# Loading a 96-row input as full 128-partition transfers in a fused spectral and feed-forward kernel

## Chip, cores and metric

The kernel runs on one core of one Trainium2 chip. The metric is the device time of one execution in microseconds, the median of several runs. All arithmetic is fp32; large products are split into rounded high and low parts.

## What is computed

```python
X = np.fft.rfft(x, axis=1)                  # x: 2 x 3008 x 256
Yr = Xr @ w_r - Xi @ w_i + b_r
Yi = Xr @ w_i + Xi @ w_r + b_i
Yr, Yi = soft_threshold(Yr, 0.01), soft_threshold(Yi, 0.01)
y = np.fft.irfft(Yr + 1j * Yi, n=3008, axis=1).reshape(6016, 256)
h = y @ moe_w_in                            # 256 x 2048
y = (h * np.cos(h)) @ moe_w_out             # 2048 x 256
h = y @ moe2_w_in
out = (h * np.clip(h + 3, 0, 6) / 6) @ moe2_w_out
```

## The kernel before

The DFT of length 3008 = 47 x 64 is done in two steps. In the first (`dft1`, L556 to L575), the 47 points of each residue class lie on partitions, sequence 0 on partitions 0 to 46 and sequence 1 on 64 to 110, in the tile `xt`; row 47 of each is zero. The 256 channels are cut in 2 halves (`DC`) of 16 rounds (`ROUNDS`) of 8 channels (`RCH`), and one round is 8 x 2 x 2 = 32 small multiplications of 47x64 by 47x48 fp32 (L563), which the profile shows as 64 matmul records and as many weight loads. Each round fills two PSUM banks, which ScalarE (L858) and VectorE (L1211) copy to the tile `u`. TensorE is ahead of these copies by at most four rounds.

The second stage (`dft2` L587, `mix` L599 to L615, inverse L633) works on 24 pairs of frequencies and needs all 16 rounds of `u`, the tables `f`, the mixing weights `wh` and `wl` and the constants `consts`. The split of the mixing weights stands between rounds: VectorE forms one sum behind round 9 (L1214), ScalarE the high part behind round 11 (L898), and GpSimd then the low part (L1494). Then come the last step of the inverse DFT (L648) and the two feed-forward layers (L677 to L741), which take most of the time. Ahead of everything TensorE does 7 passes on zeros (L555, 14 records).

All large transfers are issued by SP in the order in which they stand in the program (L405 to L453). x is laid out by the host as [sequence, 48 rows, 16 rounds, 4 KB], so that a row of a transfer of n rounds is n x 4 KB long and rows lie 64 KB apart in DRAM. `X_RANGES` cuts the 16 rounds into 8 ranges, and each range is loaded by two transfers, one for each sequence, into partitions 0 to 47 and 64 to 111 (L408). A semaphore for each range counts 16 for each transfer, and TensorE waits for 32 ahead of the range's first round. Among the ranges stand `w_mix` (L420), the first part of the tables `f` (L414) and `consts` (L423); behind them the other parts of the tables (L414, L416), two small pad transfers within DRAM (L447), the first feed-forward weights (L430) and `c2s` (L452). SP waits for the pads and then, for each pair of frequencies, issues the store of a result (L438), the load of an earlier one (L443) and one more chunk of weights.

```python
X_RANGES = ((0, 1), (1, 2), (2, 4), (4, 7), (7, 10), (10, 13), (13, 15), (15, 16))
F_SPLIT, F_PARTS = 19, ((0, 2), (2, 10), (10, 19), (19, 24))
```

Of the kernel before, what the change touches and what calls it, by code (L numbers as in the profile page):

```python
# [28 lines left out]
BATCH, SEQ, DIM, FF = 2, 3008, 256, 2048  # L29
LAM = 0.01  # L30
P = 128
N1, N2 = 47, 64
K1 = (N1 + 1) // 2
DC = DIM // P
ROWS = N1 + 1
IDLE_PASSES = 7
ROUNDS, RCH = 16, P // 16
X_RANGES = ((0, 1), (1, 2), (2, 4), (4, 7), (7, 10), (10, 13), (13, 15), (15, 16))
F_SPLIT, F_PARTS = 19, ((0, 2), (2, 10), (10, 19), (19, 24))
TOKENS = BATCH * SEQ  # L40
HALF = K1
GROUP = 5
# [35 lines left out]
def mixer_program(nc, x, w_mix, cst, c1, f, c2, w_ff, out):  # L78
# [7 lines left out]
    with ctx:  # L86
# [34 lines left out]
        xt = early.place("xt", [P, ROUNDS, DC, RCH, N2], fp32)  # L121
# [104 lines left out]
        def sem(name):  # L226
            return ctx.enter_context(nc.semaphore(name))

        w_in, consts_in, c1_in, idle_set = sem("w_in"), sem("consts_in"), sem("c1_in"), sem("idle_set")
        x_in = [sem(f"x_in{i}") for i in range(len(X_RANGES))]  # L230
        f_in = [sem(f"f_in{i}") for i in range(len(F_PARTS))]
# [171 lines left out]
        def _(sp):  # L403

            def load_x(i):  # L405
                at = slice(*X_RANGES[i])
                for b in range(BATCH):
                    sp.dma_start(xt[b * N2:b * N2 + ROWS, at, :, :, :], x[b, :, at, :, :, :]).then_inc(x_in[i], 16)  # L408

            def load_f(i):  # L410
                first, last = F_PARTS[i]
                if last <= F_SPLIT:
                    at = 0 if first == 0 else first + 1
                    sp.dma_start(f1[:, at:last + 1, :, :], f[:, at:last + 1, :, :]).then_inc(f_in[i], 16)  # L414
                else:
                    sp.dma_start(f2[:, :, :, :], f[:, 1 + F_SPLIT:, :, :]).then_inc(f_in[i], 16)  # L416

            for i in range(5):
                load_x(i)
            sp.dma_start(wraw[:, 0:2, :, :], w_mix).then_inc(w_in, 16)  # L420
            load_x(5)
            load_f(0)
            sp.dma_start(consts[:, :], cst).then_inc(consts_in, 16)  # L423
            for i in range(6, len(X_RANGES)):
                load_x(i)
            for i in range(1, len(F_PARTS)):
                load_f(i)

# [123 lines left out]
        def _(pe):  # L552
# [5 lines left out]
            def dft1(t):  # L558
                for n in range(RCH):
                    for b in range(BATCH):  # L560
                        rows = slice(b * N2, b * N2 + N1)
                        for c in range(DC):
                            mm = pe.matmul(bank[c * N2:(c + 1) * N2, 2 * (t % 4) + b, n * 2 * K1:(n + 1) * 2 * K1],  # L563
                                           xt[rows, t, c, n, :], c1s[rows, :], start=True, stop=True)
                            if n == RCH - 1:
                                mm.then_inc(dft1_done[b], 1)

            for t in range(ROUNDS):
                for i, (first, last) in enumerate(X_RANGES):
                    if t == first:  # L570
                        pe.wait_ge(x_in[i], 2 * 16)
                if t >= 4:
                    pe.wait_ge(u_act, t - 3)
                    pe.wait_ge(u_dve, t - 3)
                dft1(t)  # L575
# [1224 lines left out]
```

## Time and profile before

| | us |
|---|---|
| median of 3 runs | 1164.45 (1162.8 to 1166.9) |
| the profiled execution | 1164.18 |
| its span | 1162.4 |
| TensorE busy | 1127.7 (97%) |
| ScalarE / VectorE / GpSimd busy | 856.9 / 795.9 / 773.1 |
| first start and last end of the first DFT's matmuls | 5.13 to 60.8 |

The span is the time from the first to the last instruction of the profiled execution; some 2 us lie around it. The busy time of an engine is an average over all stages, so the page's 40 slices and the windows of single stretches say more about one stage. The chain of waits follows the work that ended last back to the start.

### The profile page before, as it was taken

What the parts mean: (1) busy time and instruction counts of PE and PEld (TensorE: products, weight loads), DVE (VectorE), ACT (ScalarE), POOL (GpSimd) and SP (SyncE); (2) the same over time, 40 slices, a digit from 0 to 9 for tenths busy, and PEclk for the clock granted to TensorE, in tenths of its full rate; (3) what the DMA queues carried; (4) which work ended last, traced back from release to release, by engine and by line L of the source; (5) the groups of instructions that cost most, each with busy time, mean ns of one, the idle gap of its engine ahead of it and who ended that gap; (6) DMA issues with size and microseconds to landing.
All of it is one profiled execution on the core that took longest, in us unless ns stands there. A gap on an engine that the chain in (4) does not pass through costs nothing.

```text
span 1162.4 us, 19018 instructions
## 1 busy us (share of the span) xinstructions
PE 1127.7 (97%) x6694; PEld 963.7 (83%) x6694; DVE 795.9 (68%) x1128; ACT 856.9 (74%) x1471; POOL 773.1 (67%) x645
## 2 busy tenths in 40 slices
PE   4589999999999999999999999999999999999998
PEld 4589999988888888888888888888888888888898
DVE  1159875788888888888888887756455556555544
ACT  1157767778888888888888988767667667677665
POOL 0136667895876867858758999956657657557444
PEclk9999999999999999999999999999999999999999
DMA  9716446301001011010021130010100100100000
GB/s 173 205 45 194 138 138 218 127 14 56 1 28 46 1 37 37 1 37 37 1 73 55 55 109 1 7 67 1 37 37 2 55 19 1 69 1 1 37 1 32
DMA packets 37605, 63.70 MB, mean 55 GB/s; under 512 B 3320, under 2 KB 20184, under 8 KB 37032
## 3 DMA queue, kind: packets, MB, share of 16 engines
q1 hardware_dynamic: 37368, 62.47, 17.6%
q8 instruction: 54, 0.88, 0.3%
q14 instruction: 39, 0.32, 0.1%
q10 hardware_dynamic: 144, 0.02, 0.0%
HBM read 38.10 MB, written 24.48 MB: 54 GB/s over the span
## 4 chain that ended last, share of the span: by engine, by line
PE 95%; issue 2%; DMA 1%; DVE 1%; ACT 0%; POOL 0%; SPq 0%; DVEq 0%
PE banks L741 41%; PE banks L719 36%; PE banks L677 3%; PE banks L697 3%; PE banks L587 2%; PE banks L563 2%; PE banks L648 2%; PE banks L633 1%; PE banks L612 1%; PE banks L613 1%; PE banks L615 1%; PE banks L599 1%; DMA xt<-in_x 1%; PE banks L603 0%; PE banks L600 0%
## 5 line engine op out<-in xcount | busy, mean ns | idle before, releaser
L1605 POOL TENSOR_TENSOR gb_lo<-gb,gbh 128x512 fp32r<-128x512 f32 (+1 forms) x352 | 467.0, 1337 | 262.3 <-ACT gbh L1100 259.7
L741 PE MATMUL banks<-gb_lo,w1h 128*128 128x512 f32 (+1 forms) x704 | 272.4, 387 | 0.0
L741 PE MATMUL banks<-gbh,w_lo 128*128 128x512 f32 (+1 forms) x704 | 272.4, 387 | 0.0
L741 PE MATMUL banks<-gbh,w1h 128*128 128x512 f32 (+1 forms) x704 | 272.4, 387 | 0.0
L1100 ACT ACTIVATE gbh<-gb 128x512 fp32r<-128x512 f32 (+1 forms) x352 | 218.8, 622 | 72.1 <-DVE gb L1341 59.1
L1341 DVE SCALAR_TENSOR_TENSOR gb<-gb,banks 128x512 f32<-128x512 f32 (+1 forms) x144 | 96.9, 673 | 134.4 <-ACT gb L1093 134.4
L741 PEld LDWEIGHTS banks<-gbh,w1h 128*128 128x128 f32 x704 | 132.1, 188 | 26.0
L741 PEld LDWEIGHTS banks<-gbh,w_lo 128*128 128x128 f32 x704 | 132.2, 188 | 25.9
L741 PEld LDWEIGHTS banks<-gb_lo,w1h 128*128 128x128 f32 x704 | 132.1, 188 | 25.8
L1087 ACT ACTIVATE gb<-gb,half_pi 128x512 f32<-128x512 f32 x160 | 115.2, 720 | 33.7 <-DVE gb L1328 33.1
L719 PE MATMUL banks<-th,sh 128*128 128x512 f32 (+1 forms) x352 | 136.4, 388 | 0.0
L719 PE MATMUL banks<-t_lo,sh 128*128 128x512 f32 (+1 forms) x352 | 136.2, 387 | 0.0
L719 PE MATMUL banks<-th,s_lo 128*128 128x512 f32 (+1 forms) x352 | 136.2, 387 | 0.0
L1306 DVE TENSOR_TENSOR banks<-banks,u 128x512 f32<-128x512 f32 (+1 forms) x88 | 61.0, 693 | 65.7 <-PE banks L719 59.9
L719 PE MATMUL banks<-th,w_lo 128*128 128x512 f32 (+1 forms) x264 | 102.2, 387 | 0.0
L719 PE MATMUL banks<-th,w1h 128*128 128x512 f32 (+1 forms) x264 | 102.2, 387 | 0.0
L719 PE MATMUL banks<-t_lo,w1h 128*128 128x512 f32 (+1 forms) x264 | 102.1, 387 | 0.0
L1580 POOL TENSOR_TENSOR t_lo<-t,th 128x512 fp32r<-128x512 f32 (+1 forms) x74 | 102.1, 1381 | 0.0
L1093 ACT ACTIVATE gb<-banks,three 128x512 f32<-128x512 f32 (+1 forms) x144 | 96.7, 672 | 0.9 <-DVE banks L1306 0.9
L1335 DVE TENSOR_TENSOR gb<-banks,gb 128x512 f32<-128x512 f32 x120 | 82.4, 687 | 19.3 <-ACT gb L1087 19.0
L1328 DVE SCALAR_TENSOR_TENSOR gb<-gb,banks 128x512 f32<-128x512 int32 x120 | 81.7, 681 | 9.5 <-ACT gb L1081 9.5
L1050 ACT ACTIVATE u<-banks 128x512 f32<-128x512 f32 (+1 forms) x88 | 51.6, 586 | 43.9 <-PE banks L719 43.9
(135 smaller groups left out, 2135.0 us busy)
## 6 DMA issues: line engine op xcount, KB each, us to landing
t<-x_spill SPq DMA_DIRECT2D x20, 512.0 KB, 4.8
w<-in_w_ff SPq DMA_DIRECT2D x32, 256.0 KB, 3.6
v<-y_spill SPq DMA_DIRECT2D x24, 260.0 KB
y_spill<-y SPq DMA_DIRECT2D x24, 256.0 KB, 2.2
x_spill<-yt SPq DMA_DIRECT2D x10, 512.0 KB, 3.5
out_y<-yt SPq DMA_DIRECT2D x10, 512.0 KB, 3.6
x_spill<-xs SPq DMA_DIRECT2D x10, 470.0 KB, 3.5
xt<-in_x SPq DMA_DIRECT2D x6, 576.0 KB, 20.1
```

Of the source, the lines that this page charges most:

```text
L719: mm = pe.matmul(bank[:, to, 0:w], up_block(whole, sums, p, a), x[q % 2][:, b, 0:w], start=(start and n == 0), stop=(n == 2), skip_group_c ...
L741: mm = pe.matmul(bank[:, y_bank(tile) + c, 0:w], wt[:, at:at + P], a[:, 0:w], start=(p == 0 and e == 0 and n == 0), stop=(p == PAIRS - 1 a ...
L1050: act.activation(u1[:, 0:w], bank[:, x_bank(s), 0:w], ACT.Copy).then_inc(u1_done, 1)
L1087: act.activation(gb[n % RING_G][:, :], gb[n % RING_G][:, :], ACT.Sin, bias=half_pi[:, :], scale=-1.0).then_inc(b_cos, 1)
L1093: act.activation(gb[n % RING_G][:, 0:w], h_block(s, i), ACT.Relu, bias=three[:, :]).then_inc(b_ramp, 1)
L1100: act.activation(gbh[n % RING_H][:, 0:w], gb[n % RING_G][:, 0:w], ACT.Copy).then_inc(b_gh, 1)
L1306: dve.tensor_tensor(bank[:, BANK2, 0:w], bank[:, BANK2, 0:w], u1[:, 0:w], ALU.add).then_inc(c11_done, 1)
L1328: dve.scalar_tensor_tensor(out=g[:, :], in0=g[:, :].bitcast(i32), scalar=-2.0 * math.pi, in1=h_block(s, i), op0=ALU.mult, op1=ALU.add).the ...
L1335: dve.tensor_tensor(g[:, :], h_block(s, i), g[:, :], ALU.mult).then_inc(b_g, 1)
L1341: dve.scalar_tensor_tensor(out=g[:, 0:w], in0=g[:, 0:w], scalar=6.0, in1=h_block(s, i), op0=ALU.min, op1=ALU.mult).then_inc(b_g, 1)
L1580: pool.tensor_tensor(tl[q % 2][:, b, 0:w], tf[q % 2][:, b, 0:w], th[q % 2][:, b, 0:w].bitcast(fp32), ALU.subtract).then_inc(t_lo, 1)
L1605: pool.tensor_tensor(gbl[n % RING_G][:, 0:w], gb[n % RING_G][:, 0:w], gbh[n % RING_H][:, 0:w].bitcast(fp32), ALU.subtract).then_inc(b_gl, 1)
```

## The change

Each sequence of x is padded to 64 rows by the host, with zeros, so that a transfer covers all 128 partitions, and one transfer loads a range for both sequences. There are 9 ranges in place of 8, cut differently; `w_mix` stands behind the fourth range, the first part of the tables ahead of the last two, and `consts` behind all of x. The first part of the tables takes 4 pairs' worth in place of 2, the second as much less. TensorE waits for 16 in place of 32. The arithmetic is the same.

```diff
-ROWS = N1 + 1
-X_RANGES = ((0, 1), (1, 2), (2, 4), (4, 7), (7, 10), (10, 13), (13, 15), (15, 16))
-F_SPLIT, F_PARTS = 19, ((0, 2), (2, 10), (10, 19), (19, 24))
+X_RANGES = ((0, 1), (1, 2), (2, 4), (4, 6), (6, 9), (9, 12), (12, 14), (14, 15), (15, 16))
+F_SPLIT, F_PARTS = 19, ((0, 4), (4, 10), (10, 19), (19, 24))
...
             def load_x(i):
                 at = slice(*X_RANGES[i])
-                for b in range(BATCH):
-                    sp.dma_start(xt[b * N2:b * N2 + ROWS, at, :, :, :], x[b, :, at, :, :, :]).then_inc(x_in[i], 16)
+                sp.dma_start(xt[:, at, :, :, :], x[:, at, :, :, :]).then_inc(x_in[i], 16)
...
-            for i in range(5):
+            for i in range(4):
                 load_x(i)
             sp.dma_start(wraw[:, 0:2, :, :], w_mix).then_inc(w_in, 16)
-            load_x(5)
+            for i in range(4, 7):
+                load_x(i)
             load_f(0)
+            for i in range(7, len(X_RANGES)):
+                load_x(i)
             sp.dma_start(consts[:, :], cst).then_inc(consts_in, 16)
-            for i in range(6, len(X_RANGES)):
-                load_x(i)
             for i in range(1, len(F_PARTS)):
                 load_f(i)
...
-                        pe.wait_ge(x_in[i], 2 * 16)
+                        pe.wait_ge(x_in[i], 16)
...
-    xd = np.zeros((BATCH, ROWS, ROUNDS, DC, RCH, N2), x.dtype)
+    xd = np.zeros((BATCH, N2, ROUNDS, DC, RCH, N2), x.dtype)
     xd[:, 0:N1] = x[:, n, :].reshape(BATCH, N1, N2, DC, ROUNDS, RCH).transpose(0, 1, 4, 3, 5, 2)
+    xd = xd.reshape(P, ROUNDS, DC, RCH, N2)
```

## Rows read from the trace of the kernel before

**Rows 1.** The page's 40 slices: TensorE, DMA engines, GB/s.

```profile
PE   4589999999999999999999999999999999999998
...
DMA  9716446301001011010021130010100100100000
GB/s 173 205 45 194 138 138 218 127 14 56 1 28 46 1 37 37 1 37 37 1 73 55 55 109 1 7 67 1 37 37 2 55 19 1 69 1 1 37 1 32
```

**Rows 2.** Waits, 0 to 61 us: total us, times, longest.

```profile
PE banks L563 <- issue: 23.5, 5, 6.8
PE banks L563 <- DMA xt<-in_x: 3.3, 2, 2.7
```

**Rows 3.** TensorE timeline, 0 to 62 us: start, length, records, idle before.

```profile
5.13 3.78 PE L563 MATMUL banks<-c1s,xt 47*64 47x48 f32 x128 [0.59 <-DMA xt<-in_x]
11.58 2.47 PE L563 MATMUL banks<-c1s,xt 47*64 47x48 f32 x81 [2.66 <-DMA xt<-in_x]
18.61 3.66 PE L563 MATMUL banks<-c1s,xt 47*64 47x48 f32 x127 [4.56 <-issue]
29.12 3.66 PE L563 MATMUL banks<-c1s,xt 47*64 47x48 f32 x127 [6.85 <-issue]
38.82 3.66 PE L563 MATMUL banks<-c1s,xt 47*64 47x48 f32 x127 [6.04 <-issue]
47.43 3.66 PE L563 MATMUL banks<-c1s,xt 47*64 47x48 f32 x127 [4.95 <-issue]
52.22 8.55 PE L563 MATMUL banks<-c1s,xt 47*64 47x48 f32 x307 [1.12 <-issue]
```

**Rows 4.** Queue 8, quarter microseconds from 15.50, 26.25, 35.75, 44.75, 49.50, 53.25.

```profile
q8 instruction: 1, 0.02, 39.0%
q8 instruction: 1, 0.02, 26.9%
q8 instruction: 1, 0.02, 26.6%
q8 instruction: 1, 0.02, 27.6%
q8 instruction: 1, 0.02, 29.9%
q8 instruction: 1, 0.02, 24.1%
```

**Rows 5.** Windows: engines' busy times; last are granted clock, DMA share, GB/s.

```profile
16.00:18.00 2.00, 0.00 (x0) 0.00 (x0) 0.00 (x0) 0.00 (x0) 0.00 (x0) 1.00 1.05 166
18.00:20.00 2.00, 1.39 (x52) 1.40 (x56) 0.00 (x0) 0.00 (x0) 0.00 (x0) 1.00 0.99 154
20.00:22.00 2.00, 2.00 (x87) 2.00 (x79) 0.60 (x2) 0.62 (x2) 0.00 (x0) 1.00 0.95 154
46.00:48.00 2.00, 0.57 (x20) 0.57 (x24) 0.00 (x0) 0.00 (x0) 0.00 (x0) 1.00 1.02 393
48.00:50.00 2.00, 2.00 (x85) 2.00 (x84) 0.80 (x2) 0.49 (x1) 0.00 (x0) 1.00 1.08 391
```

**Rows 6.** Windows of the first transfers of x.

```profile
2.00:2.50 0.50, 0.50 (x4) 0.50 (x4) 0.00 (x0) 0.49 (x2) 0.00 (x0) 1.00 0.87 267
2.50:3.00 0.50, 0.50 (x4) 0.50 (x4) 0.00 (x0) 0.15 (x1) 0.00 (x0) 1.00 1.19 319
```

**Rows 7.** SP's queue, timeline: the first and last issues of x.

```profile
0.73 4.63 SPq L408 DMA_DIRECT2D xt<-in_x  x10
...
7.75 1.83 SPq L408 DMA_DIRECT2D xt<-in_x  x4
```

**Rows 8.** Issues, us to landing: the last of x (at 9.16); a lone 512 KB.

```profile
xt<-in_x SPq DMA_DIRECT2D x1, 192.0 KB, 36.0
...
x<-x_spill SPq DMA_DIRECT2D x1, 512.0 KB, 4.2
```

**Rows 9.** TensorE timeline, 60 to 90 us: the second stage's L587.

```profile
61.50 2.08 PE L587 MATMUL banks<-f,u 64*128 64x128 f32 x16 [0.73 <-ACT u L858]
65.77 2.08 PE L587 MATMUL banks<-f,u 64*128 64x128 f32 x16 [2.19 <-DVE xrl L1223]
71.91 1.17 PE L587 MATMUL banks<-f,u 64*128 64x128 f32 x16
...
79.65 1.16 PE L587 MATMUL banks<-f,u 64*128 64x128 f32 x16
```

## The prediction

> **What bounds the kernel now.** I read the page's slices first. TensorE is busy at nine tenths or more in all but the first two of 40 slices of 29 us, and there the 16 DMA engines are at 9 and 7 tenths while 173 and 205 GB/s move [rows 1]. So the part that the change touches is the first 61 us, and everything behind it is a chain of TensorE work: whatever the first part gives back moves the end by the same amount, as long as nothing behind it needs a transfer that comes later than now.
>
> The obvious reading is that TensorE waits for x. The waits of the first 61 us say otherwise: its matmuls (L563) waited 3.3 us for transfers of x and 23.5 us, in five pieces, for "issue", which is time for which the profile shows no releaser [rows 2]. The timeline of TensorE shows the shape of it: 128 and 81 records, then four bursts of 127, then 307 without a break [rows 3]. One round of the first DFT is 64 records (32 multiplications, two records each), so 81 ends 17 records into round 3, whose data had landed with that of round 2. A stop in mid-round is no wait for x. A burst of 128 records is 256 instructions, since each has its weight load, and queue 8, "instruction", carries one packet of 0.02 MB for each burst, at 15.50, 26.25, 35.75, 44.75 and 49.50 us [rows 4]; TensorE starts again 3.1, 2.9, 3.1, 2.7 and 2.7 us after them [rows 3, 4]. I read this as: TensorE gets its program in blocks of 256 instructions through the same DMA engines that carry the data, and the next block is asked for when the one before it begins. The packet then came 7.64 us (18.61 to 26.25), 6.63, 5.93, 2.07 and, with the engines idle, 1.03 us (52.22 to 53.25) later [rows 3, 4].
>
> What makes the packet slow is the transfer of x. While only x moves, the engines show 0.95 to 1.05 busy at 166, 154 and 154 GB/s, mean 158; from 46 to 50 us, mostly with 128-partition transfers of the tables and weights in flight, just as busy, at 393 and 391 [rows 5]. There the packet took 2.07 us. So a transfer of 48 rows keeps the engines occupied at 40% of what they can carry, and the block waits behind it.
>
> **The change part by part.**
> 1. *Padding.* A round of x grows from 384 to 512 KB: 16 rounds from 6.29 to 8.39 MB. At 158 GB/s the old x costs 39.8 us. At 392 GB/s the new one costs 21.4 us, 1.34 us a round. The x rows keep their distance in DRAM (64 KB), and the trace has no transfer that is both 128 rows high and so spaced. Bounds: 158 (the rate hangs on the rows' place in DRAM and not on their number) and 393. Nearest is the stretch from 2.5 to 3.0 us, x alone with the two halves of three single rounds in flight: 319 GB/s at the same spacing [rows 6]. It is too high for the first bound, so I take 392. The Trainium skill ("DMA: Bandwidth & Descriptors", Bandwidth) puts the limit of a load from HBM at about 358 GB/s for a core; an estimate from that page would end the sum below 0.9 us later (1148.2). The rows show 391 and 393 moving, so the measurement decides.
> 2. *Nine transfers in place of 16.* Each issue takes some 0.42 us on SP [rows 7]; seven fewer are 3 us of a queue that is ahead of the data by 15 us or more. Worth nothing; its cover is that backlog. The first transfer is now one of 512 KB; the trace's lone transfer of that size lands in 4.2 us [rows 8], so at 4.9 us against a start of 5.13 now. Nothing again.
> 3. *Other cuts and order.* x ranges of at most 3 rounds as now; w_mix goes ahead of round 6, consts behind x, the first table part grows from 192 to 320 KB. The last x lands at 4.9 + 15 x 1.34 + 1.34 (w_mix) + 0.84 (table) = 27.2 us; now it lands at 9.16 + 36.0 = 45.2 [rows 7, 8]. Then 3.70 MB are left (consts, three table parts, pads, six weight chunks, c2s), 9.4 us: the engines are loaded until about 36 us. The tables and consts are there by 33 us, before the second stage asks for them.
> 4. *The wait on x counts 16 in place of 32*: nothing.
>
> **The sum.** The first stop comes 209 = 81 + 128 records in, so the first block boundary is at record 81, at 5.13 + 81 x 0.0286 = 7.4 us (0.0286 = 3.66/128). Its packet came at 15.5, 8.1 us later [rows 4]. While x moves I scale the packet's delay by the rate, 158/392 = 0.40: 3.2 us for the first and 3.1 for those behind it, plus 2.9 from packet to start. Between the two measured ends (2.07 us behind short rows at full rate, 7.64 behind x now) that is nearer to the lower, since the load in rows 5 differs in row length too. Behind x, with the load of the rows at 48 us, the period is the measured 4.8 us (47.43 to 52.22) [rows 3].
> Restarts: 13.5, 19.5, 25.5, 30.3, 35.1 us, in place of 18.61, 29.12, 38.82, 47.43, 52.22. The data is ahead of them: the last x at 27.2. From the fifth restart the remaining records take 8.55 us as now, with the engines nearly idle. The first DFT ends at 43.7 in place of 60.8 us: **17.1 us less**. What follows keeps its distances: the weights of the mixing are split by rounds, not by time; SP's store of the first result, now at about 79 us, would be at 62, behind an empty queue.
> The profiled execution took 1164.18 us with a span of 1162.4; the sum is 1147.1 against it, and 1147.3 against the median of 1164.45, 0.3 us apart. I forecast **1147.3 us**. A measurement of this kernel tells about 0.3%, 3.5 us, from no change.
> With the bounds of the block's delay: 2.07 us throughout gives restarts 12.4, then every 4.8 to 31.6, 20.6 us less, 1143.8. Its delay unchanged while x moves gives 18.4, 28.9 (x is over), 33.7, 38.5 and, with idle engines, 42.1: 10.1 us less, 1154.3.
>
> **Rivals.**
> *The block's delay does not fall* with a faster x: 1154.3, as just worked out. For it: what waits ahead of the block may be a number of rows, and a row is as long as before. Against: the delay fell to 2.07 with the rate [rows 4, 5]. Chance 0.13.
> *The blocks stop nothing any more*, and TensorE waits for x alone. Then x's rounds 6 to 8 land at 4.9 + 9 x 1.34 = 17.0 us and ten rounds of 1.78 us (8.55/307 x 64) follow: the end at 34.8, 26.0 us less, 1138.5. For it: with the engines idle, the 307 records show no stop [rows 3]. Against: a period of 3.56 us (8.55 for 307 records) needs a delay of about 1 us or less, and none so short was seen behind data. Chance 0.10. The Trainium skill ("Runtime: NRT & Kernel Launch", Instruction fetch mechanics) says that fetching a new block of instructions is mostly hidden; by that rule this rival would be the result, and the stops of 4.56 to 6.85 us [rows 3] speak against it here.
> *TensorE's clock rises earlier.* The first two multiplications of the second stage take 2.08 us for 16 records and later ones 1.16 [rows 9]: 1.2 GHz until about 71.5 us and 2.4 GHz from then on, while the granted clock reads 1.00 in every stretch [rows 5]. Were the second stage to begin at the higher level, its first 2.08 + 2.08 + 4.06 us (67.85 to 71.91) would halve: 4.1 us more, 1143.2. Against: 8.55 us of unbroken DFT left it at 1.2 GHz [rows 3, 9], and the change lengthens no unbroken stretch. Chance 0.06. The Trainium skill ("TensorE: Matmul & The Clock Gate", Part 1) says that sustained activity releases the higher clock; that the multiplications behind 8.55 us of it still ran at the lower one does not follow that rule.
> *Slower: the rate of x stays at 158 GB/s*, because it is set by rows 64 KB apart and not by how many partitions a transfer reaches. Then x's 8.39 MB take 53 us, each block is late as now until the end of it, and restarts fall at 18.4, 28.9, 39.4, 49.9 and 60.4: 8.2 us more, 1172.7. It decides when five periods of d + 2.9 us from 7.4 pass 52.2, that is d over 6.06 us, a rate under 158 x 7.64/6.06 = 199 GB/s. For it: long transfers of x never went faster. Against: 267 and 319 GB/s for x alone at the start [rows 6]. Chance 0.05.
> That the edit does nothing is excluded: bytes and transfers change in any case.
>
> **How the numbers follow.** The forecast has 0.66. The range of **1138 to 1156 us** takes in its own bounds (1143.8 to 1154.3), the unchanged delay with 2 us for the spread of the runs, the earlier clock and the hidden blocks, and leaves out the slower case and strays on both sides. Faster by over 0.3% is every case but the slower one and a part of unforeseen loss: 0.93; within 0.3%: 0.02; slower: 0.05.
>
> **What would show it.** Right: windows of x at over 350 GB/s with the engines busy; the last x landed near 27 us; bursts of 127 or 128 records that still end in mid-round, about 6 us apart, each some 2.9 us behind a packet of queue 8; the last L563 near 44 us. Wrong: rates near 160 (the slower rival); rates near 390 with stops of 6 us (unchanged delay); stops that end with a landing of x or none at all (hidden blocks); 16 records of L587 in 1.16 us from the start (clock). The forecast falls if the packets turn out not to lead the restarts.

## The result and the profile after

The changed kernel takes 1147.08 us (median of 4 runs, 1146.73 to 1148.03) against 1163.62 us of the kernel before beside it: ratio 0.9856, interval 0.9832 to 0.9879, 16.5 us less. The forecast was 1147.3, 17.1 us less. The profiled execution has a span of 1145.2 us, 17.2 less than before. Line numbers are one lower from the first DFT on (L562 for L563).

The page's slices show where the time went: the work of the DMA engines, 9 and 7 tenths of the first two slices before, is now mostly in the first, at over twice the rate (381 GB/s against 173). The lines are TensorE, the DMA engines and GB/s.

```profile
PE   7899999999999999999999999999999999999998
...
DMA  9255456001010020020021120110100200100100
GB/s 381 78 152 173 130 190 220 23 1 56 1 49 26 1 74 1 1 74 1 1 93 56 56 93 0 37 38 1 46 29 1 74 1 1 70 1 1 37 1 33
```

The timeline of TensorE, against [rows 3]; columns are start, length, records and the idle time before:

```profile
4.99 6.04 PE L562 MATMUL banks<-c1s,xt 47*64 47x48 f32 x209 [0.45 <-DMA c1s<-in_c]
12.41 3.67 PE L562 MATMUL banks<-c1s,xt 47*64 47x48 f32 x127 [1.38 <-issue]
18.81 3.66 PE L562 MATMUL banks<-c1s,xt 47*64 47x48 f32 x127 [2.73 <-issue]
24.95 3.66 PE L562 MATMUL banks<-c1s,xt 47*64 47x48 f32 x127 [2.48 <-issue]
31.09 3.66 PE L562 MATMUL banks<-c1s,xt 47*64 47x48 f32 x127 [2.48 <-issue]
35.04 8.83 PE L562 MATMUL banks<-c1s,xt 47*64 47x48 f32 x307 [0.30 <-issue]
44.60 2.08 PE L586 MATMUL banks<-f,u 64*128 64x128 f32 x16 [0.73 <-ACT u L857]
...
54.86 1.16 PE L586 MATMUL banks<-f,u 64*128 64x128 f32 x16
```

The bursts still end in mid-round, after 209, 336, 463, 590 and 717 records, at the same places in the program as before. A full burst is 127 records and as many weight loads. Only the stops between the bursts are shorter, 9.4 us in all against 23.5 [rows 2]. The first DFT ends at 43.87 in place of 60.77 us, 16.9 us earlier, and the third multiplication of the second stage starts at 54.86 in place of 71.91 [rows 9], 17.05 us earlier: what follows kept its distances to 0.2 us. The waits of the first 50 us say the same (total, times, longest); x no longer appears among them for TensorE:

```profile
PE banks L562 <- issue: 9.4, 5, 2.7
```

Queue 8 in the quarter microseconds from 9.75, 16.25, 22.25, 28.50 and 32.50, against [rows 4]:

```profile
q8 instruction: 1, 0.02, 25.2%
q8 instruction: 1, 0.02, 27.5%
q8 instruction: 1, 0.02, 27.7%
q8 instruction: 1, 0.02, 27.4%
q8 instruction: 1, 0.02, 26.4%
```

They lead the restarts by 2.7, 2.6, 2.7, 2.6 and 2.5 us, where it was 2.7 to 3.1. The second to the fifth come 3.84, 3.44, 3.55 and 1.41 us behind the restart ahead of them, where it was 7.64, 6.63, 5.93 and 2.07. That these packets are TensorE's program is borne out by their number in the whole kernel, before and after: 54 for 6694 matmul records and as many weight loads, one for every 248 of these:

```profile
q8 instruction: 54, 0.88, 0.3%
```

Windows of two microseconds (the last three columns are the granted clock, the DMA share and GB/s), against [rows 5]:

```profile
6.00:8.00 2.00, 2.00 (x84) 2.00 (x84) 0.56 (x1) 0.49 (x1) 0.00 (x0) 1.00 0.99 418
...
20.00:22.00 2.00, 2.00 (x88) 2.00 (x84) 0.56 (x1) 0.49 (x1) 0.00 (x0) 1.00 0.99 403
22.00:24.00 2.00, 0.47 (x19) 0.31 (x11) 0.56 (x1) 0.49 (x1) 0.00 (x0) 1.00 1.03 402
```

The engines are as busy as before, 0.99 to 1.08, and carry 402 to 446 GB/s from 4 to 24 us in place of some 158. The last x was issued at about 5.7 us and took

```profile
xt<-in_x SPq DMA_DIRECT2D x1, 512.0 KB, 21.3
```

so it landed at 27.0 us, in place of 45.2 [rows 7, 8].

### The profile page after: what moved, and what is told of

Its sections match the earlier page's. It is cut to its first block, busy times and chain, and to the rows that moved or that the text cites. A ratio compares the mean times of both kernels' runs of the same rounds, so it can differ in the third digit from the quotient of the medians.

```text
span 1145.2 us, 19011 instructions
## 1 busy us (share of the span) xinstructions
PE 1127.5 (98%) x6694; PEld 963.5 (84%) x6694; DVE 795.9 (69%) x1128; ACT 856.8 (75%) x1471; POOL 774.6 (68%) x645
## 3 DMA queue, kind: packets, MB, share of 16 engines
q1 hardware_dynamic: 37640, 64.56, 16.5%
## 4 chain that ended last, share of the span: by engine, by line
PE 97%; issue 1%; DVE 1%; DMA 0%; ACT 0%; POOL 0%; DVEq 0%
PE banks L740 41%; PE banks L718 36%; PE banks L676 3%; PE banks L696 3%; PE banks L562 3%; PE banks L586 2%; PE banks L647 2%; PE banks L632 1%; PE banks L611 1%; PE banks L612 1%; PE banks L614 1%; PE banks L598 1%; PE banks L602 0%; PE banks L599 0%; DMA c1s<-in_c 0%
```

## The experiments

My theory had three links: the partitions that a transfer reaches set the rate of x; the rate sets how late TensorE's next block of instructions comes; the blocks, not x, stop the first DFT. Rivals were the new cuts and order, the 64 KB between rows in DRAM, and waits for x itself.

**pad_only**, width without the new order. The edit against the kernel before; the host's padding and the wait for 16 are those of the change, and the ranges, the table parts and the order stay:

```diff
-                for b in range(BATCH):
-                    sp.dma_start(xt[b * N2:b * N2 + ROWS, at, :, :, :], x[b, :, at, :, :, :]).then_inc(x_in[i], 16)
+                sp.dma_start(xt[:, at, :, :, :], x[:, at, :, :, :]).then_inc(x_in[i], 16)
```

> The kernel before with x padded and one transfer of 128 rows for each of the old 8 ranges, in the old order and cuts. Width theory (the number of partitions of a transfer sets its rate, and the rate sets how late the block of instructions comes): x moves at about 420 GB/s, restarts of the first DFT within 1.5 us of those of the changed kernel (12.4, 18.8, 25.0, 31.1, 35.0), time 1146 to 1150. Order theory (the new cuts and order bring a good part): restarts two or more us later each, time 1152 to 1160.

Measured 1146.91 us, ratio 0.9841 (0.9824 to 0.9857); restarts 12.57, 18.69, 25.10, 31.24, 35.20. All of the gain is there, and the 0.2 us to the changed kernel are within the noise.

**order_only**, the other half of the change:

```diff
+X_RANGES = ((0, 1), (1, 2), (2, 4), (4, 6), (6, 9), (9, 12), (12, 14), (14, 15), (15, 16))
+F_SPLIT, F_PARTS = 19, ((0, 4), (4, 10), (10, 19), (19, 24))
...
-            load_x(5)
+            for i in range(4, 7):
+                load_x(i)
             load_f(0)
+            for i in range(7, len(X_RANGES)):
+                load_x(i)
             sp.dma_start(consts[:, :], cst).then_inc(consts_in, 16)
```

> The kernel before with the new ranges, order and table parts alone; x stays in 48 rows for each sequence, two transfers for each of the 9 ranges. Width theory: the restarts of the first DFT stay within 1.5 us of 18.6, 29.1, 38.8, 47.4 and 52.2, ratio 0.997 to 1.002. Order theory: at least 3 us less than before.

Measured ratio 0.9998 (0.9985 to 1.0012); restarts 18.61, 29.40, 39.10, 45.78, 50.57. The last two came 1.65 us earlier than in the kernel before, a little more than I had written, and the time did not tell it from no change. The new order is worth at most some 2 us beside slow transfers, and pad_only shows no gain from it beside fast ones.

**before_round0**, no need for x:

```diff
-                                           xt[rows, t, c, n, :], c1s[rows, :], start=True, stop=True)
+                                           xt[rows, 0, c, n, :], c1s[rows, :], start=True, stop=True)
...
-                for i, (first, last) in enumerate(X_RANGES):
-                    if t == first:
-                        pe.wait_ge(x_in[i], 2 * 16)
+                if t == 0:
+                    pe.wait_ge(x_in[0], 2 * 16)
...
+            for i in range(1, len(X_RANGES)):
+                pe.wait_ge(x_in[i], 2 * 16)
```

> The kernel before, but TensorE waits for the first range only and every round of the first DFT reads the data of round 0 (so the rest of x is loaded and not used; the other ranges are waited for behind the last round). Block theory (TensorE stops for its instructions, which are late behind x): the bursts and stops stay, restarts within 1 us of 18.6, 29.1, 38.8, 47.4 and 52.2, time 1162 to 1166. Data theory (it stops for x): the first DFT runs through and ends at about 35 us, the second stage starts behind the last x at 45 us, time 1147 to 1150.

Measured 1165.05 us, ratio 0.9994 (0.9984 to 1.0003). Its timeline of TensorE:

```profile
5.06 5.86 PE L563 MATMUL banks<-c1s,xt 47*64 47x48 f32 x209 [0.52 <-DMA xt<-in_x]
18.31 3.66 PE L563 MATMUL banks<-c1s,xt 47*64 47x48 f32 x127 [7.39 <-issue]
29.64 3.66 PE L563 MATMUL banks<-c1s,xt 47*64 47x48 f32 x127 [7.67 <-issue]
39.61 3.67 PE L563 MATMUL banks<-c1s,xt 47*64 47x48 f32 x127 [6.32 <-issue]
47.95 3.66 PE L563 MATMUL banks<-c1s,xt 47*64 47x48 f32 x127 [4.67 <-issue]
53.55 8.83 PE L563 MATMUL banks<-c1s,xt 47*64 47x48 f32 x307 [1.95 <-issue]
```

One thing differs from [rows 3]: the pause of 2.66 us behind 128 records, the only long wait for x, is gone, and the first 209 records run through. It gained nothing, since the block asked for in the middle of them comes when it comes. All the stops stay. The first grew to 7.39 us by that pause, three more are a little longer and one (4.67 us) is shorter, so that the last restart is 1.3 us later than before, just outside what I wrote. TensorE had all the data that it reads from 5 us on and still stopped: x's landing is not what it waits for.

**two_halves**, padded rows in two transfers of 64:

```diff
-                sp.dma_start(xt[:, at, :, :, :], x[:, at, :, :, :]).then_inc(x_in[i], 16)
+                for b in range(BATCH):
+                    rows = slice(b * N2, (b + 1) * N2)
+                    sp.dma_start(xt[rows, at, :, :, :], x[rows, at, :, :, :]).then_inc(x_in[i], 16)
...
-                        pe.wait_ge(x_in[i], 16)
+                        pe.wait_ge(x_in[i], 2 * 16)
```

> The changed kernel with the same padded x, the same cuts and order, but each range loaded by two transfers of 64 rows. If the time of a transfer hangs on the share of the partitions that it reaches (half of them), 64 rows take as long as 48: 2.4 us a round, about 215 GB/s, a block delay near 6 us, restarts near 16, 24, 33, 41 and 46, time 1156 to 1159. If the bytes alone count, or padding as such helps, as the changed kernel: 1147. If whatever is narrower than 128 moves at 158 GB/s: over 1165.

Measured 1162.86 us, ratio 0.998 (0.997 to 0.9991). Its windows, and the first restarts in its timeline:

```profile
24.00:28.00 4.00, 1.53 (x57) 1.53 (x60) 0.00 (x0) 0.00 (x0) 0.00 (x0) 1.00 1.01 218
28.00:32.00 4.00, 2.13 (x79) 1.96 (x75) 1.12 (x2) 0.98 (x2) 0.00 (x0) 1.00 0.96 208
```

```profile
16.78 3.93 PE L564 MATMUL banks<-c1s,xt 47*64 47x48 f32 x127 [1.74 <-issue]
26.47 3.66 PE L564 MATMUL banks<-c1s,xt 47*64 47x48 f32 x127 [5.76 <-issue]
35.34 3.66 PE L564 MATMUL banks<-c1s,xt 47*64 47x48 f32 x127 [5.22 <-issue]
44.50 3.66 PE L564 MATMUL banks<-c1s,xt 47*64 47x48 f32 x127 [5.49 <-issue]
```

The rate was forecast right, 208 to 218 GB/s: 64 rows in the time of 48, 2.4 us for a round of two halves either way. The time was not: the first three periods are 8.9 to 9.7 us where I had 8 to 9, the load lasts to 54 us, a fifth stop of 3.04 us ends only at 51.20, and the time is 4 us over the end of my span, against 1147 for one transfer of the same bytes. Padding and new order together are worth some 2 us beside transfers to one half; that one transfer spans both halves is worth the rest. The number of transfers is not the cost: rows_2k below issues two for each range as well and keeps the rate. The Trainium skill ("SBUF — State Buffer", Door 1: The DMA port swizzle) says that a transfer's rate depends on how many of 16 ports its partitions reach, and that partitions 0 to 63 reach eight. The Trainium skill ("SBUF — State Buffer", "Can I just issue two DMAs to hit both halves?") says that two transfers on the two halves run one after the other. The 27.2 GB/s for a port of the first of these sections gives, as an estimate, 218 GB/s for 64 rows, and 163 for 48, whose busiest ports carry the eight rows of the 64 while the others carry four; the 208 to 218 here and the 158 of [rows 5] agree.

**spaced_68k**, rows of x 68 KB apart:

```diff
-    xd = np.zeros((BATCH, ROWS, ROUNDS, DC, RCH, N2), x.dtype)
-    xd[:, 0:N1] = ...
+    xd = np.zeros((BATCH, ROWS, ROUNDS + 1, DC, RCH, N2), x.dtype)
+    xd[:, 0:N1, 0:ROUNDS] = ...
```

> The kernel before with the rows of x 68 KB apart in DRAM in place of 64 KB. Width theory: 150 to 170 GB/s while x moves, as before, ratio 0.997 to 1.003. Spacing theory (rows a power of two apart slow each other): the rate of x rises over 200 GB/s and the time falls by 5 us or more.

Measured ratio 1.0002 (0.9992 to 1.0011). From 12 to 24 us 148 GB/s moved, just under what I wrote; in the kernel before it was 160 in the same window. Rows off the power of two are no faster: the spacing of 64 KB is not the limit.

**rows_2k**, pieces of 2 KB:

```diff
-                sp.dma_start(xt[:, at, :, :, :], x[:, at, :, :, :]).then_inc(x_in[i], 16)
+                for c in range(DC):
+                    sp.dma_start(xt[:, at, c, :, :], x[:, at, c, :, :]).then_inc(x_in[i], 16)
...
-                        pe.wait_ge(x_in[i], 16)
+                        pe.wait_ge(x_in[i], DC * 16)
```

> The changed kernel with each range loaded by two transfers of 128 rows, one for each channel half, so that the pieces of a row are 2 KB and not 4 KB or more; bytes, rate and order as before. If a fixed number of pieces stands ahead of the block of instructions (about 16 of up to 4 KB on each engine), its delay behind x falls from 3.5 to about 2.2 us, periods from 6.2 to 4.8 us, restarts near 12.1, 16.9, 21.7, 26.5, 32.6, time 1144 to 1145.5. If a fixed amount of bytes stands ahead: as the changed kernel, 1147, or a little later for the smaller pieces.

Measured 1148.85 us, ratio 0.9859 (0.9844 to 0.9874). Restarts 13.11, 19.50, 25.91, 32.05, 37.10; packets at 17.00, 23.25 and 29.50, so delays of 3.9, 3.75 and 3.6 us. In the window from 20 to 22 us the queue of the data shows these packets (number, MB, share), rows_2k first and the changed kernel second:

```profile
q1 hardware_dynamic: 404, 0.77, 105.4%
q1 hardware_dynamic: 202, 0.81, 99.3%
```

That is 1.9 KB for a packet against 4.0 on average, at the same delay. My theory of pieces fell, and with it the reason that the prediction gave for the 2.07 us at 47 us ("short rows").

What fits better is an amount of bytes. The table takes the delay, less the 1.0 us that it has with idle engines, times the rate of one of 16 engines, for one interval of each kernel:

| kernel, interval | delay | GB/s | ahead of the block |
|---|---|---|---|
| before, 18.61 to 26.25 | 7.64 | 158 | 6.6 x 9.9 = 65 KB |
| two_halves, 26.47 to 32.50 | 6.03 | 213 | 5.0 x 13.3 = 67 KB |
| after, 18.81 to 22.25 | 3.44 | 409 | 2.4 x 25.6 = 61 KB |
| rows_2k, 19.50 to 23.25 | 3.75 | 388 | 2.75 x 24.2 = 67 KB |

The packets are read to a quarter of a microsecond, so each product stands to 2 to 6 KB. The other intervals of these kernels and of rest_behind (below) that lie well inside the load give 58 to 76 KB, and one of two_halves (16.78 to 23.50) gives 88. The first block of the changed kernel gives 37 KB, and blocks asked for near the end of the load at most 32 KB, among them the one of 2.07 us in the kernel before (27 KB). So some 60 to 75 KB stand ahead on each engine in the midst of the load; this is an estimate from these intervals, not shown by a change of that amount.

**rest_behind** and **paced**, less load at the same work:

```diff
             sp.dma_start(consts[:, :], cst).then_inc(consts_in, 16)
+            sp.wait_ge(dft1_done[1], DC * 14)
             for i in range(1, len(F_PARTS)):
                 load_f(i)
```

> The changed kernel with one wait on SP behind consts: the other table parts, the pads, the first weights and c2s are issued when round 13 of the first DFT is done. If the blocks are late because of whatever the engines carry, the fourth and fifth restarts come earlier (29 to 31 and 33 to 34.5 in place of 31.1 and 35.0), with the first three unchanged, time 1144.5 to 1146.5. If only transfers of x delay them: unchanged, 1147. If the later tables come too late for the second stage: over 1148, with a wait of TensorE for f.

Measured 1143.43 us, ratio 0.9819 (0.9802 to 0.9835). Its timeline:

```profile
17.95 3.66 PE L563 MATMUL banks<-c1s,xt 47*64 47x48 f32 x127 [2.46 <-issue]
24.09 3.66 PE L563 MATMUL banks<-c1s,xt 47*64 47x48 f32 x127 [2.48 <-issue]
28.31 10.48 PE L563 MATMUL banks<-c1s,xt 47*64 47x48 f32 x381 [0.56 <-issue]
```

The fourth stop nearly goes (0.56 us) and the fifth goes, as soon as nothing is queued behind consts, so tables and weights delay a block as x does. The whole came out 1 us below my span, and not all of it is the edit's. The first three restarts (11.83, 17.95, 24.09) are 0.6 to 0.9 us earlier than in the changed kernel, though the edit holds back only what stood behind x and consts in the queue. With it goes a higher clock of TensorE at the start of this execution: its first 128 records took 2.34 us, where the kernel before took 3.78 [rows 3], and the granted clock then fell.

```profile
4.62 2.34 PE L563 MATMUL banks<-c1s,xt 47*64 47x48 f32 x128
...
9.00:40.00 31.00, 24.15 (x863) 23.34 (x859) 7.84 (x14) 7.65 (x14) 4.74 (x2) 0.50 0.63 250
...
50.00:51.00 1.00, 1.00 (x11) 0.87 (x11) 0.73 (x2) 0.00 (x0) 0.65 (x1) 1.00 0.00 0
```

In the second stage the clock rose again 1.1 us sooner behind the stage's start: the third L587 starts 9.17 us behind the first, against 10.26 in the changed kernel. So, as an estimate from these traces, some 2 of the 4.0 us between the two spans are left for the stops. SP had no issue pending from 6.7 us on and the stops that end at 17.95 and 24.09 are of 2.46 and 2.48 us, about as in the changed kernel, so a blocked SP is not their cause.

The edit of paced, in which the loop takes the place of the changed kernel's issues of x and `w_mix`:

```diff
+X_RANGES = tuple((t, t + 1) for t in range(16))
...
+            for t in range(ROUNDS):
+                if t >= 4:
+                    sp.wait_ge(dft1_done[1], DC * (t - 3))
+                load_x(t)
+                if t == 6:
+                    sp.dma_start(wraw[:, 0:2, :, :], w_mix).then_inc(w_in, 16)
             load_f(0)
...
             sp.dma_start(consts[:, :], cst).then_inc(consts_in, 16)
+            sp.wait_ge(dft1_done[1], DC * 15)
             for i in range(1, len(F_PARTS)):
                 load_f(i)
```

> The changed kernel with x in 16 ranges of one round, each issued when the round four before it is done, w_mix behind round 6, and the later tables, pads and weights when round 14 is done, so that at most some two rounds stand ahead of a block of instructions. Block theory: delays of 1 to 2.3 us in place of 3.5, periods of 3.6 to 4.9 us, the first DFT over at 36 to 39 us in place of 43.9, time 1139 to 1143. Data theory (what counts is x being early): TensorE waits for x in each round, time over 1147.

Measured 1144.71 us, ratio 0.9829 (0.9809 to 0.985), outside both spans. The delays did fall where x moved at its own pace (packets at 17.75, 23.50, 28.25, 33.25 and 37.50 behind restarts at 16.74, 20.68, 25.99, 30.78 and 35.54: 1.0, 2.8, 2.3, 2.5 and 2.0 us), but one stop at 13 us grew to 3.7:

```profile
12.34 0.68 PE L562 MATMUL banks<-c1s,xt 47*64 47x48 f32 x16 [0.46 <-DMA xt<-in_x]
16.74 3.66 PE L562 MATMUL banks<-c1s,xt 47*64 47x48 f32 x127 [3.72 <-issue]
```

The block asked for at 9.94 came at 14.25, 4.3 us later: seven rounds and w_mix had been issued by then. A lead of four rounds is not a short queue.

**after_again, rest_again, x_first**, side by side on one chip; the last has this edit:

```diff
-            load_f(0)
             for i in range(7, len(X_RANGES)):
                 load_x(i)
+            sp.wait_ge(dft1_done[1], DC * 14)
+            load_f(0)
             sp.dma_start(consts[:, :], cst).then_inc(consts_in, 16)
```

> The changed kernel once more, on the same chip as the two below: 1146 to 1148.5.

> The kernel with the later tables and weights issued behind round 13, once more: 1142.5 to 1145, its interval below that of the changed kernel, if the gain seen once (3.7 us) is one of the kernel.

> As the kernel with the rest behind, but the first table part and consts are issued behind round 13 too, so that only x and w_mix load the engines ahead of it: the load ends 2 us sooner, near 24 us. If a block is late only as far as data stands ahead of it when it is asked for: first three restarts as there (11.8, 18.0, 24.1), the fourth at 27.6 to 28.0 in place of 28.3, time 0.3 to 1 us less. If the first table part comes too late for the second stage (it lands 3 us behind its issue): a wait of TensorE for f, and 0 to 2 us more.

Measured 1146.67, 1144.04 and 1143.81 us; ratios 0.9835 (0.9821 to 0.9848), 0.9816 (0.9802 to 0.9829) and 0.9808 (0.9795 to 0.9822). So rest_again is 2.6 us below the changed kernel by the medians, but the intervals of the ratios overlap, where I had written that they would not; x_first is 2.9 us below, with intervals that just touch. Between those two nothing is told apart. x_first's timeline:

```profile
12.38 3.66 PE L563 MATMUL banks<-c1s,xt 47*64 47x48 f32 x127 [1.38 <-issue]
18.28 3.66 PE L563 MATMUL banks<-c1s,xt 47*64 47x48 f32 x127 [2.25 <-issue]
24.69 15.64 PE L563 MATMUL banks<-c1s,xt 47*64 47x48 f32 x561 [2.75 <-issue]
41.07 2.08 PE L587 MATMUL banks<-f,u 64*128 64x128 f32 x16 [0.73 <-DVE u L1211]
...
51.48 1.17 PE L587 MATMUL banks<-f,u 64*128 64x128 f32 x16
```

Its load ends at 24 us (51 GB/s from 24 to 26), and from 24.69 on no block stops anything: the packets come 0.7 to 0.9 us behind each further 127 records. That is the plain form of the theory, three stops with load and none without, in one run. The third restart came later than I wrote (24.69, not 24.1), and no gain over rest_again showed in the time. The first table part was not late.

## Why the prediction was right, and where it was not

- *TensorE stops for instructions and not for x.* Shown by before_round0 and by x_first.
- *The rate of x is set by the partitions that a transfer reaches.* Shown by pad_only and two_halves, with the spacing in DRAM excluded by spaced_68k. I took 392 GB/s from tables and weights, which move at 390 and 392 GB/s from 28 to 32 us of the changed kernel too; from 4 to 24 us, mostly x, it was 402 to 446. The 358 GB/s that the prediction names beside its figure was passed in all these windows. The last x landed at 27.0 us against 27.2.
- *The delay of a block follows the rate.* Forecast 3.2 and 3.1 us, then 2.07; measured 2.4 for the first (7.3 to 9.75), then 3.84, 3.44, 3.55 and 1.41. The step that failed is "Behind x, with the load of the rows at 48 us, the period is the measured 4.8 us": the third period was 6.14 us. The load behind x delayed a block as x did. The 2.07 us came from a block asked for near the end of the load (47.43, with the engines loaded until about 52), and not from short rows.
- *The restarts.* Forecast 13.5, 19.5, 25.5, 30.3, 35.1; measured 12.41, 18.81, 24.95, 31.09, 35.04. The third restart was 0.55 us early, the third period 1.34 us too long and the fourth (3.95 us) 0.85 too short. These errors cancel to 0.1 us at the fifth restart. That, and so the hit of the total to 0.2 us, is luck; the difference of the two kernels was missed by 0.6 us.
- *A block of 256 instructions.* A full burst is 127 records and 127 weight loads, 254 instructions and not the 256 of the prediction. Two more for each block would make 256; no row shows them.
- *The rest keeps its distances.* 16.9 us at the end of the first DFT, 17.2 in the span; 0.15 of the rest is the clock, which rose that much sooner behind the start of the second stage.
- *Rivals.* The unchanged delay is excluded by 3.4 to 3.8 us against 7.64; the hidden blocks by the stops; the slower case by spaced_68k. The clock did not come up with the second stage's start: L586 takes 2.08 us at 44.60 and 1.16 at 54.86, 10.26 us later, against 10.41 before. In the other traces this distance is 9.17 to 10.42 us, and 9.63 in after_again, the changed kernel once more: the clock alone moves single executions by about 1 us.
- *Open.* Why blocks asked for near the end of the queue wait less than 60 KB would take: 1.41 us in rest_behind (24.09 to 25.50) while consts landed only at 27.9, and 1.41 in the changed kernel at 31.09 with weights still landing until about 34. The engine that carries the block may have been through with its share; no run tells.

## What to carry to other kernels

When an engine's bursts end at places that no data boundary explains, count the instructions between the stops. Here a full burst was always 127 matmul records with their weight loads, 254 instructions, a block of the program that came through the busy DMA engines. A gain may then come from a shorter wait of the next block behind data, through wider transfers or by issuing later what is needed later, and not from data arriving sooner. And two transfers to the halves of the partitions took about twice as long here as one transfer over all of them, even where a quarter of that one is padding.

## What was not expected of the hardware

Unbroken first-DFT work did not raise TensorE's clock: behind 15.64 us of it in x_first, 16 records of L587 still take 2.08 us, the level of 1.2 GHz. They take 1.17 us from 51.48 on, 10.4 us later, behind the dense multiplications of the mixing, at 2.4 GHz. The granted clock in the windows of that trace reads 1.00 at both levels. In rest_behind it tells them apart: 0.50 from 9 to 40 us and through both L587 of 2.08 us, 1.00 from 50 to 51 us. There, and in rest_again, rows_2k and paced, the first DFT began at the higher level, behind the 7 passes on zeros, and fell to the lower one in its course: in rest_behind at about 8.2 us, in a wait of 1.34 us for x. The Trainium skill ("TensorE: Matmul & The Clock Gate", Part 1) ties the higher clock to sustained matmul activity; 15.64 us of unbroken first DFT in x_first did not bring it.
